# Weight splits moved between GpSimd, ScalarE and VectorE, and to the end of each step; the first up product moved between the early transposes

## The edit

GpSimd splits pieces 0 and 1 only, and no longer waits for VectorE's normalisation before piece 1. Pieces 2 and 3 are split by ScalarE and VectorE ahead of step 0. In each step of tile 0, both splits stand after the high (ScalarE) and low (VectorE) part of g, and before exponents, normalisation and maxima. TensorE runs the first 256 columns of the first up product in two pairs, around the last early transposes, and the last early values after them. VectorE makes one early low part of x ahead of the sums and normalisation of the last early half block.

```diff
-    BY_POOL = 4
+    BY_POOL = 2
...
                     pool.wait_ge(pool_hi, n + 1)
-                    if n == 1:
-                        pool.wait_ge(e_p_dve, 1)
...
             split(0)
             early_normalise(4)
-            for n in range(1, BY_POOL):
-                split(n)
+            split(1)
...
             early_transposed(4)
+            pe.wait_ge(e_x_lo, 4)
+            pe.wait_ge(*split_count(0))
+            up_part(0, 0, 0, slice(0, 256))
+            up_part(0, 0, 1, slice(0, 256))
             early_transposed(5)
+            up_part(0, 0, 2, slice(0, 256))
+            up_part(0, 0, 3, slice(0, 256))
             early_values(4)
             early_values(5)
-            pe.wait_ge(e_x_lo, 4)
-            pe.wait_ge(*split_count(0))
-            for dc in range(ND):
-                up_part(0, 0, dc, slice(0, 256))
             pe.wait_ge(e_x_lo, 6)
...
+            for n in range(BY_POOL, AHEAD):
+                split(n)
             act.wait_ge(consts_here, 16)
...
                         first_relu(c)
-                    if t <= 0 and AHEAD + 2 * c < NP:
-                        split(AHEAD + 2 * c)
                     hi(c)
...
+                if t <= 0:
+                    for n in range(AHEAD + 2 * (s + 1), min(AHEAD + 2 * (s + 1) + 2, NP)):
+                        split(n)
+                if t == NT - 1:
+                    split(NP + 2 * i)
+                    split(NP + 2 * i + 1)
                 if s in group_at:
                     exponents(group_at[s], 0)
                 if s - 1 in group_at:
                     exponents(group_at[s - 1], 1)
-                if t <= 0 and AHEAD + 2 * c + 1 < NP:
-                    split(AHEAD + 2 * c + 1)
-                if t == NT - 1:
-                    split(NP + 2 * i)
-                    split(NP + 2 * i + 1)
...
             early_copy_pt(1, 1)
+            early_x_low(1, 1)
             early_sums(2, 1)
             early_normalise(2, 1)
-            early_x_low(1, 1)
             early_copy_pt(2, 0)
...
+            for n in range(BY_POOL, AHEAD):
+                split_low(n)
             dve.wait_ge(consts_here, 16)
...
                     activate(c)
-                    if t <= 0 and AHEAD + 2 * c < NP:
-                        split_low(AHEAD + 2 * c)
                     lo(c)
...
+                if t <= 0:
+                    for n in range(AHEAD + 2 * (s + 1), min(AHEAD + 2 * (s + 1) + 2, NP)):
+                        split_low(n)
                 if s - 2 in group_at:
                     normalise(group_at[s - 2])
                 if s in group_at:
                     maxima(group_at[s], 0)
                 if s - 1 in group_at:
                     maxima(group_at[s - 1], 1)
-                if t <= 0 and AHEAD + 2 * c + 1 < NP:
-                    split_low(AHEAD + 2 * c + 1)
```

## What the kernel has to compute

```python
# q, k, v: (4, 8, 576, 64)
scores = scale * np.matmul(q, k.transpose(0, 1, 3, 2))
rel = pos[:, None] - pos[None, :]
scores = np.where((rel >= 0) & (rel < 64), scores, -1000000000.0)
attn = np.exp(scores - np.max(scores, axis=-1, keepdims=True))
attn = attn / (np.sum(attn, axis=-1, keepdims=True) + 1e-09)
x = np.matmul(attn, v)          # then reshaped to (2304, 512)
# first layer, w_in (512, 2048), w_out (2048, 512)
r = np.maximum(x @ w_in, 0.0)
x = (s * (r * r) + b) @ w_out
# second layer, same shapes
h = x @ w_in2
out = (np.maximum(h, 0.0) + alpha * np.minimum(h, 0.0)) @ w_out2
```

## Where the time went without the edit

| what | before |
|---|---|
| median of 3 runs | 886.29 us |
| the profiled execution | 886.29 us, span 884.0 us |
| TensorE busy | 870.4 us (98%) |
| VectorE / ScalarE / GpSimd busy | 416.4 / 289.2 / 55.8 us |
| mean granted TensorE clock | 0.996 of full speed |
| granted clock, 15 to 20 us / 20 to 25 us | 0.72 / 0.60 |
| TensorE busy, 30 to 35 / 35 to 40 / 40 to 45 us | 4.38 / 4.48 / 4.75 us of 5 |
| TensorE busy, 50 to 55 / 55 to 60 / 60 to 65 us | 5.00 / 5.00 / 5.00 us of 5 |

### One profiled run, no edit

One profiled execution on the slowest core, in us unless ns is written; L12 is line 12 of the kernel. 1 busy time (PEld: TensorE's weight loads), 2 busy tenths in 40 slices (PEclk: granted clock), 3 DMA queues, 4 the chain that ended last, 5 costly groups with the idle time before them and its releaser, 6 DMA issues.

```text
span 884.0 us, 13811 instructions
## 1 busy us (share of the span) xinstructions
PE 870.4 (98%) x5628; PEld 816.5 (92%) x5628; DVE 416.4 (47%) x986; ACT 289.2 (33%) x727; POOL 55.8 (6%) x54
## 2 busy tenths in 40 slices
PE   6999999999999999999999999999999999999998
PEld 5899999999999999999999999999999999999997
DVE  6666544454444444443454444444444444444443
ACT  6566434344344344433554111111111111111111
POOL 4100000000000000000566000000000000000000
PEclk8999999999999999999999999999999999999999
DMA  7653311111121111201444001001100100100000
GB/s 251 215 161 101 118 60 53 55 66 55 55 66 62 41 55 67 72 1 64 128 127 145 15 1 42 30 1 33 39 1 27 47 0 19 54 1 7 30 1 36
DMA packets 19198, 53.05 MB, mean 60 GB/s; under 512 B 2112, under 2 KB 2112, under 8 KB 19136
## 3 DMA queue, kind: packets, MB, share of 16 engines
q1 hardware_dynamic: 19136, 52.18, 18.2%
HBM read 42.74 MB, written 9.44 MB: 59 GB/s over the span
## 4 chain that ended last, share of the span: by engine, by line
PE 93%; DVE 3%; ACT 3%; issue 0%; DMA 0%; DVEq 0%; ACTq 0%
PE hid L333 44%; PE acc L381 22%; PE acc L371 21%; PE bank_x L402 2%; PE bank_x L393 1%; ACT p L533 1%; PE bank_x L451 1%; PE bank_y L451 1%; ACT p L572 1%; ACT g L518 1%; DVE g L654 1%; DVE relu L640 1%; DVE w_in L664 0%; DVE p L738 0%; ACT w_in L528 0%
## 5 line engine op out<-in xcount | busy, mean ns | idle before, releaser
L333 PE MATMUL hid<-x,w_in 128*128 128x384 f32 (+1 forms) x2316 | 435.2, 336 | 0.0
L333 PEld LDWEIGHTS hid<-x,w_in 128*128 128x128 f32 x2316 | 406.0, 188 | 11.0 <-issue 2.6
L371 PE MATMUL acc<-g,w_out 128*128 128x384 f32 x1152 | 223.6, 337 | 1.1 <-DVE g L654 1.1
L381 PE MATMUL acc<-w_out,g 128*128 128x512 f32 x864 | 215.4, 393 | 0.4 <-DVE g L658 0.4
L371 PEld LDWEIGHTS acc<-g,w_out 128*128 128x128 f32 x1152 | 199.8, 188 | 2.8 <-DVE g L654 1.8
L381 PEld LDWEIGHTS acc<-w_out,g 128*128 128x128 f32 x864 | 160.7, 188 | 30.0 <-DVE g L658 0.8
L521 ACT ACTIVATE g<-relu 128x384 fp32r<-128x384 f32 x96 | 50.5, 526 | 332.2 <-DVE relu L648 332.2
L640 DVE SCALAR_TENSOR_TENSOR relu<-relu,consts 128x384 f32<-128x384 f32 x96 | 66.4, 692 | 152.3 <-ACT relu L508 152.3
L645 DVE TENSOR_SCALAR relu<-hid,consts 128x384 f32<-128x384 f32 x96 | 59.3, 618 | 161.5 <-PE hid L333 161.5
L508 ACT ACTIVATE relu<-hid 128x384 f32<-128x384 f32 x96 | 46.7, 486 | 130.6 <-PE hid L333 130.6
L654 DVE SCALAR_TENSOR_TENSOR g<-relu,consts,g 128x384 fp32r<-128x384 f32 x96 | 59.9, 624 | 57.4 <-ACT g L518 56.2
(11 more groups left out here) (85 smaller groups left out, 355.1 us busy)
## 6 DMA issues: line engine op xcount, KB each, us to landing
qk<-in_qk SPq DMA_DIRECT2D x15, 640.0 KB, 5.3
v<-in_v SPq DMA_DIRECT2D x18, 512.0 KB, 3.6
x_scratch<-outs SPq DMA_DIRECT2D x6, 768.0 KB, 4.1
qk<-x_scratch SPq DMA_DIRECT2D x6, 768.0 KB, 5.9
piece<-in_w_in_a SPq DMA_DIRECT2D x16, 256.0 KB, 2.6
piece<-in_w_out_a SPq DMA_DIRECT2D x16, 256.0 KB, 3.1
piece<-in_w_in_b SPq DMA_DIRECT2D x16, 256.0 KB, 2.8
piece<-in_w_out_b SPq DMA_DIRECT2D x16, 256.0 KB, 2.7
```

The costliest lines, as they stand in the source:

```text
L333: mm = pe.matmul(hid[f % 2][:, at], w_in[:, wi, f, dc, :], x[:, t % 2, xi, dc, at], start=(dc == 0 and n == 0), stop=(dc == ND - 1 and n = ...
L371: mm = pe.matmul(acc[dc][:, 0:TILE], w_out[:, wi, f, dc * 128:(dc + 1) * 128], g[:, f % 2, gi, :], start=(f == 0 and n == 0), stop=(f == N ...
L381: mm = pe.matmul(acc[a][:, :], g[:, f % 2, gi, a * 128:(a + 1) * 128], w_out[:, wi, f, :], start=(f == 0 and n == 0), stop=(f == NF - 1 an ...
```

## Timing with the edit

The kernel now needs 0.91% more time.

The changed kernel took 894.62 us (median of 5 runs, 892.38 to 895.11) against 886.31 us before (5 runs): 1.0091 times, 95% interval 1.0074 to 1.0108. It is slower by 8.3 us. Its profiled execution spans 893.1 us against 884.0 us.

The account below looks back on a forecast made before the run. After the start TensorE sets the time, 98% busy, waiting only where attention makes it wait for VectorE and ScalarE. 886.3 us plus 8.0 for three blocks plus 0.4 for the start: near 894.5 us, range 889 to 900.

Parts of the forecast that it names:

- the chain: Steps beside attention blocks: about +0.7 us per step with maxima, twice per block, normalisation 1.38 us later; p 2.75 us later.
- no slack to lend: In the second block's steps TensorE's products ended at 65.73 and transposes began at 65.83, so later p delays it.
- the sum: Whole kernel: 886.3 us before, plus 8.0 for three blocks and 0.4 for the start, near 894.5 us.
- the clock: At TensorE's gaps, up to 2.7 us: they could lower its granted clock, so the range is longer upward; no size given.
- The start: First up product no longer hides the last low part of x, 0.9 us after the last value product: about 0.4 net.
- The split of pieces 2 and 3: At the start: splitting these on ScalarE and VectorE fits in their idle time there, with no cost counted.
- The rival: Steps: splits leaving the exponents remove 1.6 us waits and 1.4 us TensorE gaps, new work fits slack; 884.5 us; faster 0.06.

## Looking back

### Why the prediction was right

**The main cause.** In each step, the change puts both VectorE halves of the weight splits (0.60 us each on the chain, 1.20 us) between the low part of g and the work for attention: ahead of the maxima in two steps of a block, and ahead of the normalisation in the third. The normalised p comes 1.8 to 2.1 us later in each of the three blocks beside the first tile, and TensorE, with no slack there, waits for it: 5.8 us in the three blocks. Behind such a wait TensorE's clock falls in some executions, which adds about 2 us. Moving only these halves behind maxima and normalisation, everything else as changed, took 883.86 us where the kernel before took 885.41 us: the whole loss was gone, and more. With only the new step order, on the old start, the kernel took 892.23 us, 6.8 us above before (5.6 to 9.0 us).

**That TensorE had no slack to lend held.** Its transposes, which had waited 0.3 us or less for p, waited 1.44 to 1.47 us in each block, 4.0 us more in all. Its down products waited 2.2 us for the low part of g instead of 1.1 us, and the rest lies in short gaps. From the up product behind the scores of block 6 on, where no first-layer splits stand beside a block any more, nothing was lost or won back (776.77 us before, 776.74 us after).

**The chain was predicted term by term, and the added terms came out smaller.** Said was 1.38 us for the two VectorE halves, plus 0.5 us for ScalarE's relu, less 0.53 and 0.69 us for the split that went away, so +0.7 us per step with maxima; then 1.38 us ahead of the normalisation; 2.75 us per block, 8.25 us in three, which the sum took as 8. Measured:

- The two halves took 1.20 us on the chain: a row's 0.69 us overlaps the next instruction, which starts 0.60 us after it. The relu took 0.39 us, and the square, which now follows a wait, 0.63 instead of 0.54 us. With 0.53 and 0.69 us gone, the second step with maxima gained 0.46 us (4.98 to 5.44 us). The normalisation came 1.20 us later behind the low part of g.
- The first step with maxima gained 0.45 us in block 3 (from the end of one low part of g at 29.64 us to the next at 35.53 us is 5.89 us, before 5.44 us), and only 0.12 us in block 4 (5.89 us, before 5.77 us). There, in the kernel before, the maxima waited for the scores: the low part of g was done at 53.45 us, the scores ended at about 54.1 us and the first maximum began at 54.16 us. The splits now fill part of that wait.
- Together 2.1, 1.8 and 1.8 us of waits, 5.8 us in all where 8 us were said.

**What filled the sum up was the clock, which had no term in the sum.** It had been named only as a reason for a range longer upward, though 889 to 900 us lies evenly about 894.5 us. In the profiled execution TensorE's granted clock fell to half behind the gaps of blocks 3 and 5, which cost 1.4 and 1.6 us: 3.0 of the 9.1 us between the spans. In another execution of the same kernel the clock stayed at 1.00 behind the same gaps, and the stretch from the second up product to the one behind the scores of block 6 took 85.41 us instead of 88.39 us: 5.76 us above the 79.65 us of before, by waits alone. That the fall comes from the standing still is shown by a kernel with ten matmuls, read by nothing, in each gap. None of its 10 executions had a mean clock of 0.994, which 8 of 12 executions of the changed kernel had. In timed runs on one chip the changed kernel took 893.27 us and with those matmuls 891.44 us, so the clock makes about 2 us of the median, with intervals that overlap.

5.8 us of waits, 1.8 us of clock and 0.4 to 1.2 us for the start come to 8.0 to 8.8 us, where 8.3 us were measured. That the time fell so close to the 894.5 us forecast is partly the luck of two errors, waits too large and clock left out of the sum.

The Trainium skill's page "TensorE: Matmul & The Clock Gate", section "What's actually happening", says that the number of slow matmuls at a start is variable from run to run of one kernel. No run here counts them, but the traces of the changed kernel differ from one execution to another in the same way: from 20 to 28 us the granted clock was 0.82 in one and 0.91 in the other.

**The start was predicted as a wait opened and partly paid for.** The last low part of x, 0.9 us behind the last value product, is now waited for (0.94 us in the changed kernel, below), and 0.4 us net of what the up product fills earlier was said, without a working:

```profile
25.45 1.55 PE L330 MATMUL hid<-x,w_in 128*128 128x128 f32 x12 [0.94 <-DVE x L711]
```

With the new start alone the kernel took 886.62 us, 1.2 us above before (0.4 to 2.0 us), which is the measure to go by. That the second up product starts at 27.97 us instead of 27.58 us shows little: with the old start it began at 26.46 us in another trace, and with the new one between 26.74 and 28.91 us in six traces (granted clock from 20 to 28 us: 0.96 in the earliest, 0.63 in the latest). The split of pieces 2 and 3 fitted in, as said: ScalarE still waited 1.13 us for the first up product after them.

**The rival had the right observation and the wrong place.** It said that getting the splits out from behind the exponents removes VectorE's 1.6 us waits and TensorE's 1.4 us of gaps, and the time falls to 884.5 us. In the changed kernel VectorE waits nearly as long at the same place, now for ScalarE's relu:

```profile
66.81 0.62 DVE L640 SCALAR_TENSOR_TENSOR relu<-relu,consts 128x384 f32<-128x384 f32 x1 [1.47 <-ACT relu L507]
```

With VectorE's maxima first and the splits behind them, the splits run in that time and the wait in the steps with maxima shrinks to 0.3 to 0.6 us. TensorE then stands still for 0.3 us from 30 to 45 us, where it had stood still for 1.4 us before, and the kernel took 883.86 us.

### What to carry to other kernels

Work that is needed by nobody soon belongs behind the operation that releases another engine, where it runs while that engine answers: here maxima first, then the splits beside the exponents. Before moving filler, list for each engine what the next instruction releases. Here 1.2 us of splits per step cost 5.8 us over three blocks ahead of the maxima and the normalisation, and nothing behind them. And a gap on the engine that sets the time should be priced twice, once for its length and once for the clock that may fall behind it.

### What was not expected of the hardware

- Gaps of the same length did not always lower TensorE's clock here. With three gaps of 1.44 to 1.47 us at the same places, one execution had the clock at half behind two of them (44 to 46 us: 0.50; 98 to 100 us: 0.51), and another had it at 1.00 throughout. A fall cost 1.4 to 1.6 us, as much as the gap itself.
- GpSimd's split of piece 1 (1.27 us from 19.02 us in the changed kernel) no longer waits for VectorE, and a VectorE row that took 0.17 us elsewhere took 0.77 us beside it, until 20.31 us, where GpSimd's ended at 20.29 us. In the second trace of the changed kernel it took 0.35 us, and again ended with GpSimd's (20.65 and 20.63 us). The Trainium skill's page "SBUF — State Buffer", section "SBUF: two separate sides", says that VectorE and GpSimd share a port pair as an exclusive lock: a GpSimd instruction, or a VectorE instruction in a two-port mode or with two inputs in SBUF, holds it to its end and the other waits. These rows agree; whether this VectorE row runs in such a mode no trace shows. The normalisation behind the row started 0.6 us later for it in the first trace; what that cost the kernel is not shown. Timeline of the changed kernel:

```profile
16.88 0.17 DVE L691 TENSOR_SCALAR rowsum<-rowsum 128x4 f32<-128x4 f32 x1
...
19.02 1.27 POOL L316 TENSOR_TENSOR w_in<-piece,w_in 128x512 fp32r<-128x512 f32 x1
...
19.54 0.77 DVE L691 TENSOR_SCALAR rowsum<-rowsum 128x4 f32<-128x4 f32 x1
```

In its second trace:

```profile
19.35 1.28 POOL L316 TENSOR_TENSOR w_in<-piece,w_in 128x512 fp32r<-128x512 f32 x1
...
20.30 0.35 DVE L691 TENSOR_SCALAR rowsum<-rowsum 128x4 f32<-128x4 f32 x1
```
